# Identity products between the routing steps and the slots' probabilities moved into the first expert tile: attention, MLP and routed experts on one core

## What was changed

PE's `warm` is gone. In its place stands `keep_clock(first, last, each)`, which for each step k of `chain` from first to last waits until DVE has done that step, and then runs `each` products of the identity with itself, four times side by side: 512 columns, the second operand read with a stride of zero. It writes to `ps[:, 3]`, where the counts come to lie too; so PE waits for a new semaphore, `rt_count`, which DVE raises when it has read the counts, and which takes the place of a step of `chain`. PE's wait for `ytok_done` is moved behind these products.

The probabilities' part is moved: on DVE from right behind `idx_slot` to behind `split_we_lo(0, 0)` and `x_lo(0)`, with the table of turns; its copy to `p_slot` to behind `x_lo(1)`, ahead of `split_we_lo(0, 1)`; and its 18 products on PE into `slot_probs()`, between `tile_x(0, 1)` and `tile_ht(0)`. Five of the routing's tiles have other places in SBUF, so that those still needed lie in no part that the first expert's weights take.

```diff
+        val_id = place("work", "val_id", [G, NG, TILES + 1], R32)
+        texp = place("work", "texp", [P, TILES])
+        te_cmp = place("work", "te_cmp", [P, TILES, NE])
+        assert top["work"] <= top["w_exp"] + 32 * K
+        top["work"] = top["w_exp"] + 48 * K
         one_a = place("work", "one_a", [G, NG, TILES])
-        val_id = place("work", "val_id", [G, NG, TILES + 1], R32)
         val_p = place("work", "val_p", [G, NG, 2 * TILES], R32)
         one_b = place("work", "one_b", [G, NG, P], R32)
-        texp = place("work", "texp", [P, TILES])
-        te_cmp = place("work", "te_cmp", [P, TILES, NE])
...
-            def warm(n):
-                for _ in range(n):
-                    mm(ps[:, 6, 0:P], ident_r[:, :], ident_r[:, :], start=True, stop=True)
-            pe.wait_ge(ytok_done, 3 * NSTEP)
+            wide_ident = ident_r[:, :].unsqueeze(1).to_broadcast([P, 4, P])
+            def keep_clock(first, last, each=1):
+                for k in range(first, last + 1):
+                    pe.wait_ge(chain, k)
+                    for _ in range(each):
+                        mm(ps[:, 3, :].rearrange("p (a q) -> p a q", a=4), ident_r[:, :], wide_ident, start=True, stop=True)
+            keep_clock(1, 6)
             pe.wait_ge(rt_dve, 1)
             nc.tensor.transpose(ps[0:NG, 0, 0:G], fresh[:, :], ident[0:G, 0:G]).then_inc(rt_pe, 1)
-            warm(4)
+            keep_clock(6, 6)
             pe.wait_ge(rt_dve, 2)
...
-            warm(4)
             pe.wait_ge(rt_dve, 3)
             mm(ps[0:G, 0, 2 * P:2 * P + NG], ones_g[0:1, :], carry[:, 0:NG], start=True, stop=True).then_inc(rt_pe, 1)
-            warm(6)
+            keep_clock(10, 15)
             pe.wait_ge(rt_dve, 4)
...
-            warm(50)
+            pe.wait_ge(rt_count, 1)
+            keep_clock(18, 31)
+            keep_clock(32, 32, 4)
+            pe.wait_ge(ytok_done, 3 * NSTEP)
             for g in range(NG):
...
             last.then_inc(rt_pe, 1)
-            pe.wait_ge(rt_dve, 7)
-            for g in range(NG):
-                last = mm(ps[:, 5, 0:2 * TILES], one_b[:, g, :], val_p[:, g, :], start=(g == 0), stop=(g == NG - 1))
-            last.then_inc(rt_pe, 1)
-            warm(30)
+            keep_clock(36, 36, 8)
             pe.wait_ge(tables, 1)
+            def slot_probs():
+                pe.wait_ge(rt_dve, 7)
+                for g in range(NG):
+                    last = mm(ps[:, 5, 0:2 * TILES], one_b[:, g, :], val_p[:, g, :], start=(g == 0), stop=(g == NG - 1))
+                last.then_inc(rt_pe, 1)
...
             tile_x(0, 1)
+            slot_probs()
             tile_ht(0)
...
-            link(vec.tensor_scalar(cnt_over[:, :], count, P / 2 - 0.5, WHOLE, ALU.add, ALU.add))
+            vec.tensor_scalar(cnt_over[:, :], count, P / 2 - 0.5, WHOLE, ALU.add, ALU.add).then_inc(rt_count, 1)
+            dve.wait_ge(rt_count, 1)
...
+                    dve.wait_ge(rt_pe, 6)
+                    link(vec.tensor_copy(p_slot[:, :], ps[:, 5, 0:TILES]))
+                    link(vec.tensor_tensor(p_slot[:, :], ps[:, 5, TILES:2 * TILES], p_slot[:, :], ALU.add))
                     split_we_lo(0, 1)
...
+            dve.wait_ge(tables, 1)
             total = nc.vector.value_load(total_tab[0:1, 0:1], min_val=NTOK // P, max_val=TILES)
             split_we_lo(0, 0)
             x_lo(0)
+            link(vec.tensor_tensor(ptok[0:G], ptok[0:G], rsum[0:G], ALU.mult))
...
+            vec.tensor_scalar(turn_tab[:, :], turn_end[:, :], 1.0 / P, float(TILES), ALU.mult, ALU.min).then_inc(turns_known, 1)
             tile_vec(0, lambda: None, first=True)
```

More of the change, by code:

```diff
@@ L232, in attention_moe_program @@
                  "xm_split k_done relu_done ksq_done ksq_is_hi ksq_split r_done rexp_done sig_done v_done y_done "
-                 "rows_done lg_sums logits_read ytok_done chain rt_dve rt_pe rt_exp exps_known turns_known tables o_half "
+                 "rows_done lg_sums logits_read ytok_done chain rt_dve rt_pe rt_exp rt_count exps_known turns_known tables o_half "
                  "weights_ready we_is_hi we_split xgt_ps xgt_is_hi xgt_done h_done relu_h ht_ps ht_is_hi ht_done "
@@ L238, in attention_moe_program @@
          xm_is_hi, xm_split, k_done, relu_done, ksq_done, ksq_is_hi, ksq_split, r_done, rexp_done, sig_done, v_done, y_done,
-         rows_done, lg_sums, logits_read, ytok_done, chain, rt_dve, rt_pe, rt_exp, exps_known, turns_known,
+         rows_done, lg_sums, logits_read, ytok_done, chain, rt_dve, rt_pe, rt_exp, rt_count, exps_known, turns_known,
          tables, o_half, weights_ready, we_is_hi, we_split, xgt_ps, xgt_is_hi, xgt_done, h_done, relu_h, ht_ps, ht_is_hi,
@@ L1324, in _ @@
             vec.tensor_scalar_add(idx_slot[:, 0:TILES], ps[:, 4, 0:TILES], FAR).then_inc(tables, 1)
[L1326 to L1329, removed]
-            vec.tensor_tensor(val_p[:, :, TILES:2 * TILES], one_a[:, :, :], last_axis(ptok_lo[0:G, 0, :], TILES),
-                              ALU.mult).then_inc(rt_dve, 1)
-            link(vec.tensor_tensor(by_turn_e[:, :, :], by_turn[:, :, :], mid_axis(room_cum[:, :], NE), ALU.mult))
-            link(vec.tensor_reduce(turn_end[:, :], by_turn_e[:, :, :], AX.X, ALU.add))
-            link(vec.tensor_scalar(late[:, :], ids, last_used[:, 0:1], float(TILES * P), ALU.is_ge, ALU.mult))
-            link(vec.tensor_tensor(turn_end[:, :], turn_end[:, :], late[:, :], ALU.add))
-            vec.tensor_scalar(turn_tab[:, :], turn_end[:, :], 1.0 / P, float(TILES), ALU.mult, ALU.min).then_inc(turns_known, 1)
-            dve.wait_ge(rt_pe, 6)
-            link(vec.tensor_copy(p_slot[:, :], ps[:, 5, 0:TILES]))
-            link(vec.tensor_tensor(p_slot[:, :], ps[:, 5, TILES:2 * TILES], p_slot[:, :], ALU.add))
             def turn_of(t):
@@ L1395, in _ @@
             x_lo(0)
+            link(vec.tensor_tensor(ptok[0:G], ptok[0:G], rsum[0:G], ALU.mult))
+            link(vec.tensor_copy(ptok_hi[0:G], ptok[0:G]))
+            link(vec.tensor_tensor(ptok_lo[0:G], ptok[0:G], ptok_hi[0:G].bitcast(F32), ALU.subtract))
+            vec.tensor_tensor(val_p[:, :, 0:TILES], one_a[:, :, :], last_axis(ptok_hi[0:G, 0, :].bitcast(F32), TILES), ALU.mult)
+            vec.tensor_tensor(val_p[:, :, TILES:2 * TILES], one_a[:, :, :], last_axis(ptok_lo[0:G, 0, :], TILES),
+                              ALU.mult).then_inc(rt_dve, 1)
+            link(vec.tensor_tensor(by_turn_e[:, :, :], by_turn[:, :, :], mid_axis(room_cum[:, :], NE), ALU.mult))
+            link(vec.tensor_reduce(turn_end[:, :], by_turn_e[:, :, :], AX.X, ALU.add))
+            link(vec.tensor_scalar(late[:, :], ids, last_used[:, 0:1], float(TILES * P), ALU.is_ge, ALU.mult))
+            link(vec.tensor_tensor(turn_end[:, :], turn_end[:, :], late[:, :], ALU.add))
+            vec.tensor_scalar(turn_tab[:, :], turn_end[:, :], 1.0 / P, float(TILES), ALU.mult, ALU.min).then_inc(turns_known, 1)
             tile_vec(0, lambda: None, first=True)
```

## The program it belongs to

```python
def reference(**kwargs):
    ...
    attn_out = _attn_ref(**attn_kwargs)          # causal by blocks of 64, 4x8 heads, 576 x 64
    x = attn_out.transpose(0, 2, 1, 3).reshape(B, S, H * D)      # 2304 tokens of 512
    x = _moe_ref(x=x, **moe_kwargs)              # token-shift MLP, 512 -> 1024 -> 512, with a gate
    return _moe2_ref(x=x, **moe2_kwargs)

def _moe2_ref(x, w_gate, w_local, w1, w2):       # 8 experts, 512 -> 1024 -> 512
    logits = x @ w_gate
    local_gate = 1 / (1 + exp(-(x @ w_local)))
    for b in range(B):
        prev_e = -1
        for s in range(S):
            fresh_e = argmax(logits[b, s])
            e = fresh_e if s == 0 or local_gate[b, s] < 0.5 or prev_e < 0 else prev_e
            prev_e = e
            p = softmax(logits[b, s])
            h = maximum(x[b, s] @ w1[e], 0)
            out[b, s] = p[e] * (h @ w2[e])
```

## Baseline

| | |
|---|---|
| median of 3 runs | 810.57 us (810.52 to 811.26) |
| the profiled execution | 811.15 us |
| its span, first to last instruction | 809.3 us |
| PE busy | 776.0 us, 96% of the span |
| DVE busy | 467.6 us, 58% |
| ACT busy | 350.1 us, 43% |
| POOL busy | 156.7 us, 19% |
| mean granted clock of PE | 0.97 of full |

### One profiled run, no edit

One profiled execution on the slowest core, in us unless ns is written; L12 is line 12 of the kernel. 1 busy time (PEld: TensorE's weight loads), 2 busy tenths in 40 slices (PEclk: granted clock), 3 DMA queues, 4 the chain that ended last, 5 costly groups with the idle time before them and its releaser, 6 DMA issues.

```text
span 809.3 us, 13256 instructions
## 1 busy us (share of the span) xinstructions
PE 776.0 (96%) x4105; PEld 681.3 (84%) x4106; DVE 467.6 (58%) x794; ACT 350.1 (43%) x673; POOL 156.7 (19%) x179
## 2 busy tenths in 40 slices
PE   5999999999999999999999988999999999999994
PEld 4787878876899999999999978878888878888883
DVE  7678787876686848577583736342221664444261
ACT  4676776766743426171532301042212654343250
POOL 3244445453200000000010000111211212122121
PEclk9999999999999999999999995599999999999998
DMA  5556666451000010101001012682100167161000
GB/s 171 184 185 202 197 206 196 136 173 40 24 0 1 1 40 1 40 1 40 1 1 39 1 78 105 218 312 95 52 26 31 39 214 267 46 227 37 15 26 9
DMA packets 42326, 74.38 MB, mean 92 GB/s; under 512 B 9334, under 2 KB 19734, under 8 KB 42276
## 3 DMA queue, kind: packets, MB, share of 16 engines
q1 hardware_dynamic: 38676, 64.30, 23.7%
q0 software_dynamic: 3600, 9.44, 3.2%
HBM read 65.30 MB, written 10.56 MB: 94 GB/s over the span
## 4 chain that ended last, share of the span: by engine, by line
PE 91%; DVE 5%; ACT 2%; issue 1%; ACTq 0%; POOL 0%; DVEq 0%; POOLq 0%
PE ps L678 20%; PE ps L679 19%; PE ps L680 19%; PE ps L631 12%; PE ps L609 4%; PE ps L610 3%; PE ps L584 3%; PE ps L802 2%; PE ps L731 2%; PE ps L668 2%; PE ps L587 1%; DVE sig L1196 1%; PE ps L773 1%; ACT we_hi L982 1%; PE ps L758 0%
## 5 line engine op out<-in xcount | busy, mean ns | idle before, releaser
L631 PE MATMUL ps<-pT,v_sb 128*128 128x320 f32 (+4 forms) x448 | 113.2, 376 | 0.0
L631 PEld LDWEIGHTS ps<-pT,v_sb 128*128 128x128 f32 (+1 forms) x448 | 76.9, 194 | 19.6 <-issue 8.6
L678 PE MATMUL ps<-we_hi,hT_hi 128*128 x176 | 73.3, 417 | 1.3 <-DVE o_sb L1373 1.3
L678 PE MATMUL ps<-we_hi,xgT_hi 128*128 x176 | 70.6, 401 | 2.2 <-DVE xgT_lo L1358 2.2
L679 PE MATMUL ps<-we_lo,xgT_hi 128*128 x176 | 70.2, 399 | 0.0
L680 PE MATMUL ps<-we_hi,xgT_lo 128*128 x176 | 70.1, 398 | 0.0
L679 PE MATMUL ps<-we_lo,hT_hi 128*128 x176 | 69.4, 394 | 0.0
L680 PE MATMUL ps<-we_hi,hT_lo 128*128 x176 | 69.3, 394 | 0.0
L1008 ACT ACTIVATE hT_hi<-ps 128x512 fp32r<-128x512 f32 x44 | 26.2, 599 | 97.2 <-PE ps L802 51.1
L678 PE MATMUL ps<-ksq_hi,wm_hi 128*128 128x384 f32 x192 | 65.7, 342 | 0.9 <-DVE yT L1206 0.9
L678 PE MATMUL ps<-xm_k_hi,wm_hi 128*128 128x384 f32 x192 | 64.8, 338 | 1.7 <-DVE ksq L1177 1.7
(11 more groups left out here) (200 smaller groups left out, 1699.3 us busy)
## 6 DMA issues: line engine op xcount, KB each, us to landing
we_raw<-w SPq DMA_DIRECT2D x12, 2048.0 KB, 9.1
qk_raw<-qkT SPq DMA_DIRECT2D x32, 576.0 KB, 3.8
v_sb<-v SPq DMA_DIRECT2D x16, 320.0 KB, 5.2
inv<-inv_scratch SPq DMA_DIRECT2D x32, 144.0 KB, 4.4
y_scratch<-ytok SPq DMA_DIRECT2D x6, 768.0 KB, 3.4
wm_raw<-w_k SPq DMA_DIRECT2D x8, 256.0 KB, 4.9
wm_raw<-w_v SPq DMA_DIRECT2D x8, 256.0 KB, 5.5
wm_raw<-w_r SPq DMA_DIRECT2D x4, 256.0 KB, 5.1
```

Source lines behind the costliest of these rows:

```text
L631: last = mm(ps[:, OUTB + half, q0 - 256 * half:q1 - 256 * half], v_sb[0:rows, j % 2, c, cols], pT[0:rows, i % 2, at + q0:at + q1], start=( ...
L678: mm(dst, a_hi, b_hi, start=(k == 0), stop=False)
```

## Expected

It took PE work to bound the kernel (91% of the chain), with unread products in the routing. Tile 0's start -12.17, slow products +0.4, moved products +0.45: -11.3 us, 799.85 profiled, 799.3 us median; range 797.2 to 802.6.

## Measured

New time over old: 0.986, so faster.

| | before | after |
|---|---|---|
| median of 4 runs | 810.8 us (810.52 to 811.26) | 799.44 us (799.03 to 800.2) |
| the profiled execution | 811.15 us | 800.2 us |
| its span | 809.3 us | 798.4 us |
| mean granted clock of PE | 0.97 | 0.985 |

The ratio is 0.986, with an interval of 0.9843 to 0.9878: 11.4 us faster. The forecast was 799.3 us, with a range of 797.2 to 802.6.

The account below looks back on a forecast made before the run.

Parts of the forecast that it names:

- L0: Point times are counted from: DVE's first read of the last logits, after PE's last MLP product; untouched by the change.
- answer of carry: Routing: b_of no longer waits 0.70 us for PE's carry product, with four identity products ahead gone; -0.65 us.
- counts: Routing, first count product to cnt_over: 1.0 us at full clock instead of 1.87; -0.87 us.
- first weights to tile 0: From the first we_hi cast through DVE's we_lo pieces and xgT_lo to tile 0's first product: 6.73 us.
- slow products of tile 0: Tile 0: 10 of its 24 products at half clock instead of 8, 0.19 us each; +0.4 us.
- moved products: The 18 probability products between tile_x(0, 1) and tile_ht(0): 2.0 us of PE, partly covered by old waits; +0.45 us.
- The other arm: Way to tile 0 through idx_slot, gather, transposes and xgT_hi: idx_slot at about 497.5, 1.2 us of cover left.
- Costing the wide products at nothing: Routing's identity products: at full clock PE keeps up and holds back nobody; cost nothing.
- Rival 1: Routing: wide products don't hold the clock, which falls by 485, and hold the counts; 801.4 us; chance 0.26.
- Rival 2: Before tile 0: gather ends last, landing 6.8 us after issue instead of 3.4; 800.8 us; chance 0.05.
- Rival 3: Clock holds through to tile 0, with no slow products there; 797.4 us; chance 0.03.
- Rival 4: Wide products: repeated operand runs as four 128-column products at half clock, 0.84 us each; 813.1 us; chance 0.04.

Follow-up runs that it names:

- narrow, waiting: The change with each identity product 128 columns wide instead of 512, same waits and counts: 800.21 us.
- no identity products: The change with all six calls of keep_clock left out: 801.76 us, and 802.1 us when the same kernel was run again.
- Table late: The change with 24 instead of 4 wide products at the step ahead of the slots' table: 799.91 us.
- probabilities early: The change with val_p right behind idx_slot and its 18 products ahead of tile 0's transposes: 799.97 us.
- move alone: The change's moved probabilities, but with the old 128-column identity products (4, 4, 6, 50 and 30, no waits) back: 805.67 us.
- trimmed: The change with val_p and its 18 products early, and a reduced number of added wide products in PE's gaps up to tile 0: 797.28 us.

## Afterwards

### Why the prediction was right

By its own steps, each against L0:

| step | predicted | measured |
|---|---|---|
| answer of carry | -0.65 | -0.41 |
| counts | -0.87 | -0.78 |
| load of w1 | 0 | +0.11 |
| first weights to tile 0 (17.38 us before) | 6.73 us: -10.65 | 6.64 us: -10.74 |
| slow products of tile 0 | +0.4 (10) | +0.77 (12) |
| moved products | +0.45 | +0.30 |
| L0 itself | 0 | -0.21 |
| sum, tile 1 | -11.3 | -10.95 |

The sum gave 799.85 us for the profiled execution, which took 800.2; that the median (799.44) lies within 0.2 of the forecast is partly luck, as L0's scatter alone is larger, and the misses of the single steps (up to 0.37) cancel in part.

- **Carry's answer** was the step that was most off in its kind. I took the answer to be there by the time DVE is through with its own two steps. But PE can only start on carry when DVE has it ready (485.02, after 0.54 us without work), and the two passes take 0.39 even at full clock, so b_of stands at 485.52 with 0.18 us of waiting. What I read as "wait gone" was "wait shorter". Little of the 0.41 is the clock: in the two executions with the clock at half from 482 on (narrow, waiting, and the second of no identity products) b_of came 5.80 and 5.79 us behind L0, against 5.69 in the change and 6.10 before. The rest goes with the four old products that stood ahead.
- **Counts**: 1.09 us from the first product to cnt_over instead of 1.87; 1.0 was predicted. The rows of L668 priced these products well. With narrow or no identity products cnt_over came 8.99 to 9.15 behind L0 against 8.27: this step is the clock's.
- **The other arm** was right in kind and nearly in size: idx_slot at 497.34 (about 497.5), at the end of DVE's list; xgT_hi done at 504.44, 1.35 us ahead of the end of the last we_lo piece, 505.79 (1.2). "Table late" found 1.7 by pushing.
- **Slow products** were taken near the one row there was. The Trainium skill (TensorE: Matmul & The Clock Gate, section "What's actually happening") tells of 6, 11 or 14 slow products in runs of one kernel; here the executions without wide products up to tile 0 show 7, 8, 10, 11 and 12, the change itself 12 and 10, and the kernel without identity products 8 and 12. The traces agree: this term is a draw, 0.19 us each, and no edit that leaves the gap open can be credited with it.
- **Moved products**: +0.30, or 0.36 by "probabilities early". The waits for h_sb and xgT_lo that stood there before cover the rest, as predicted.
- **Costing the wide products at nothing** was right. Of the steps in the table "no identity products" has only carry's answer sooner, by 0.05 us, and in one of its two executions (5.64 against 5.69).

**Rival 1** (the wide products don't hold the clock) is refuted by the windows. What it described, a clock at half by 485, happened in "narrow, waiting". That kernel measured 800.2 where the rival had 801.4, but it has no wide products at half clock ahead of the counts, for which the rival took 0.63, and seven slow products where it took ten. The rule of the Trainium skill that stood beside it (same page, section "What you observe": back-to-back products of 128 columns, in bf16, bring the full clock) found no support here: products of that width in this kernel's type neither kept the clock (narrow, waiting) nor brought it back (move alone, 0.50 throughout 484:512). No run here has bf16 products, so whether the type makes the difference stays open. **Rival 2** didn't happen: the gather's arm ended last in "move alone", "table late" and "trimmed", but behind PE's identity products or a late table, while the first two gathers landed 3.4 to 3.7 us after their issue in the change, and 3.7 to 4.4 in "table late" and "trimmed", not 6.8. **Rival 3** didn't happen in the change. With more wide products tile 0 ran at full clock and the time was 797.5, where the rival had been priced at 797.4; but there too the clock fell and was won back. **Rival 4** isn't there: six wide products take 1.67 us, 0.28 each at most, so the repeated operand costs nothing that shows.

How the 11.4 us divide depends on the order in which one counts, as the two arms cover for each other. Without any identity products, old or wide, and with the move, the kernel gains 9.3 us (801.76 against 811.03). The wide products add some 2 us by the medians (ratios of 0.9882 and 0.9887 without them, 0.986 and 0.9857 with them, with intervals that overlap in part). In the traces the first weights come 2.0 us sooner with them: 0.7 of it is the clock on the way to exp_tab, and 1.3 the load of w1. The first is shown. The second isn't the clock's: narrow waiting products, at half clock, have the load at 8.0 us. Why it goes with the missing products is open.

### What to carry to other kernels

Work that is there only to keep an engine warm must have a release and a place where nothing waits behind it: here 80 such products without one stood ahead of the gather's arm, and they didn't even hold the clock; taking them and the probability products out of the way gave 9 of the 11 us. A PE that is busy in the windows need not be at full clock: read the granted clock beside it, and measure an edit near a clock's restart from a point ahead of it and at equal numbers of slow products. Where an engine pauses anyway before a dense stage, refilling the last microseconds can be worth the whole restart (2.3 us here); filling it in front of something that is waited for is a bet on the clock.

### What was not expected

**The load of w1 without identity products.** In both executions of that kernel the first 2 MB took 9.26 and 9.24 us from the issue on SP to ScalarE's first cast, in the eleven other profiled executions 7.8 to 8.1. It isn't the clock (narrow, waiting has 8.01 at the same half clock). The DMA view of the stretch of the load, 9.4 us for this kernel and 8.0 for the change (queue: packets, MB, share of the stretch, which is why the shares can't be compared):

```profile
q1 hardware_dynamic: 528, 2.10, 61.1%
q8 instruction: 1, 0.02, 0.7%
q14 instruction: 1, 0.01, 0.2%
```

```profile
q1 hardware_dynamic: 528, 2.10, 70.8%
q14 instruction: 1, 0.01, 0.3%
```

The slow load has one packet of instructions more beside it, 0.02 MB on q8, and its last packets trickle in one by one. In both executions of this kernel that packet lies between 497 and 500, inside the load; in all eleven others it lies between 485 and 491, ahead of it. So the two go together in all thirteen. My guess is that a shorter program shifts the place at which instructions are fetched. No run moved the fetch by itself, so the cause stays open.

**Where the clock falls.** In the change it fell at 498.2, just after the 18 thin products of the slots' table and with wide products already running. In the change run again it fell at 496.2, within the first wide products behind the thin ones (which ended at 495.8), and was back at 1.00 in 500:502, to be lost again at 503. The same program can so lose, regain and lose its clock within 10 us. In "table late" it didn't fall at these products at all. Over the executions the place of each fall moved by more than a microsecond, and that of its return too; the slow products were 7 to 12. The number doesn't follow from the fall alone: in the two executions without identity products the clock fell at 485.5 and at 482, and the slow products were 8 and 12.
